# The opening of a recurrent-attention and feed-forward kernel: other engines for the first inverses, another order, eight banks

### Which function is being tuned?

```python
# r, k, v, w, a, b: (4, 8, 768, 40); float32 throughout
for t in range(S):
    y[:, :, t] = np.einsum('bhd,bhde->bhe', rt, state)
    Sa = np.einsum('bhde,bhe->bhd', state, at)
    state_decay = state * wt[:, :, None, :] - np.einsum('bhd,bhe->bhde', Sa, bt)
    state = state_decay + np.einsum('bhd,bhe->bhde', vt, kt)
...
x = y as (3072 tokens, 320)
x = square(max(x @ w_in, 0)) @ w_out                  # 320 -> 2048 -> 320
out = sum over 4 e of p[:, e] * (max(x @ w1[e], 0) @ w2[e])   # 320 -> 1024 -> 320
```

### What does the change do?

GpSimd inverts every duo but the second one (number 1), which VectorE inverts in tiles of its own; before, VectorE had the first one (number 0). In `begin` the third duo's loads and preparation stand ahead of VectorE's inversion, and GpSimd's inversion of the first duo stands right behind the arrival of its blocks. The recurrence and the preparation use all eight banks of PSUM until the end of `begin` and four of them after it (`narrow`). In stage 2 the feed-forward pieces begin two steps later (`LAG`). In the second feed-forward GpSimd's subtraction for each unit of weights is issued in eight parts. The diff, cut to its core:

```diff
@@ -41,6 +41,11 @@
         i = self.first + self.at % self.count
         self.at += 1
         return i
+    def narrow(self, count):
+        self.at = 0
+        self.count = count
     def widen(self, other):
@@ -241,14 +246,16 @@
         HEADS = [(x * NP + q, x, q) for x in range(2) for q in range(NP)]
         N_CHUNKS = 2 * NJ
-        LAG = 5
+        LAG = 7
         N_PIECES = 4 * NG
+        UNIT_PARTS = 8
         CHUNKS_INV = [(1, 5), (5, 9), (9, 13), (13, 17), (17, 21), (21, 24), (24, 27), (27, 31)]
         def nothing(*_):
             pass
-        def order(load_decays=nothing, load_keys=nothing, load_last=nothing, scan=nothing, reciprocal=nothing,
+        def order(narrow=nothing, load_decays=nothing, load_keys=nothing, load_last=nothing, scan=nothing, reciprocal=nothing,
                   scale=nothing, turn_kb=nothing, scores=nothing, save_blocks=nothing, lanes=nothing, own=nothing,
                   invert=nothing, save=nothing, bring=nothing, corner_first=nothing, corner_last=nothing,
                   right_sides=nothing, solve=nothing, update=nothing, attend=nothing, output=nothing,
@@ -304,66 +314,67 @@
                 scan(1, 0)
                 reciprocal(1, 0, 0)
                 scores(0, 1)
+                load_keys(1, 1)
                 save_blocks(0)
                 lanes(0)
-                load_keys(1, 1)
                 load_last(0)
+                own(0)
+                all_parts(0)
                 reciprocal(1, 0, 1)
                 scale(1, 0)
                 turn_kb(1, 0)
                 scan(1, 1)
                 reciprocal(1, 1, 0)
                 scores(1, 0)
+                load_keys(2, 0)
                 reciprocal(1, 1, 1)
                 scale(1, 1)
                 turn_kb(1, 1)
+                scan(2, 0)
+                reciprocal(2, 0, 0)
                 scores(1, 1)
+                load_keys(2, 1)
                 save_blocks(1)
                 lanes(1)
-                for x in range(2):
-                    load_decays(2, x)
-                    load_keys(2, x)
-                own(0)
-                all_parts(0)
-                own(1)
-                all_parts(1)
-                save(0)
-                bring(0)
+                load_last(1)
                 for g in range(2):
                     load_raw(g)
-                scan(2, 0)
-                reciprocal(2, 0, 0)
                 reciprocal(2, 0, 1)
                 scale(2, 0)
-                corner_first(0)
                 turn_kb(2, 0)
-                corner_last(0)
                 scan(2, 1)
                 reciprocal(2, 1, 0)
                 scores(2, 0)
+                reciprocal(2, 1, 1)
+                scale(2, 1)
+                turn_kb(2, 1)
+                own(1)
+                invert(1, 0)
+                scores(2, 1)
+                save_blocks(2)
+                for part in range(1, len(CHUNKS_INV)):
+                    invert(1, part)
+                save(0)
+                lanes(2)
+                bring(0)
+                own(2)
+                all_parts(2)
+                corner_first(0)
+                corner_last(0)
                 right_sides(0, 0)
-                reciprocal(2, 1, 1)
-                load_last(1)
                 solve(0, 0)
-                scale(2, 1)
                 update(0, 0)
-                turn_kb(2, 1)
                 attend(0, 0)
                 save(1)
-                scores(2, 1)
+                output(0, 0)
                 bring(1)
-                output(0, 0)
-                save_blocks(2)
                 store_y(0, 0)
+                right_sides(0, 1)
                 split_up(0)
                 split_down(0)
-                right_sides(0, 1)
                 corner_first(1)
-                lanes(2)
                 solve(0, 1)
                 corner_last(1)
-                own(2)
-                all_parts(2)
                 update(0, 1)
                 right_sides(1, 0)
                 attend(0, 1)
@@ -378,39 +389,41 @@
                 attend(1, 0)
                 split_up(1)
                 split_down(1)
+                save(2)
                 output(1, 0)
                 store_y(1, 0)
                 scan(3, 0)
                 reciprocal(3, 0, 0)
                 right_sides(1, 1)
+                bring(2)
+                corner_first(2)
+                solve(1, 1)
+                corner_last(2)
                 reciprocal(3, 0, 1)
                 scale(3, 0)
-                solve(1, 1)
-                save(2)
-                scan(3, 1)
                 update(1, 1)
                 turn_kb(3, 0)
+                attend(1, 1)
+                scan(3, 1)
                 reciprocal(3, 1, 0)
-                attend(1, 1)
-                bring(2)
+                output(1, 1)
+                store_y(1, 1)
+                for x in range(2):
+                    load_decays(4, x)
+                load_x(0)
                 scores(3, 0)
                 reciprocal(3, 1, 1)
-                output(1, 1)
-                store_y(1, 1)
                 scale(3, 1)
-                corner_first(2)
                 turn_kb(3, 1)
-                load_x(0)
-                corner_last(2)
                 scores(3, 1)
+                for x in range(2):
+                    load_keys(4, x)
                 save_blocks(3)
-                for x in range(2):
-                    load_decays(4, x)
-                    load_keys(4, x)
                 lanes(3)
                 own(3)
                 for part in range(2):
                     invert(3, part)
+                narrow()
             def stage(j):
                 ahead = j + 2 < NJ
@@ -784,13 +804,18 @@
                                   stop=n == 2 * UNITS - 1 and m == 1, skip_group_check=True)
                 t.then_inc(down_b, 1)
+            def narrow():
+                banks_u.free.update({i: free for i, free in banks_a.free.items() if i >= 4})
+                banks_a.narrow(4)
             def end_a():
                 pe.drain().then_inc(ended_a, 1)
-                banks_u.free.update(banks_a.free)
+                banks_u.free.update({i: banks_a.free[i] for i in range(4)})
                 banks_u.widen(banks_a)
             pe.wait_ge(const_loaded, 16)
-            order(turn_kb=turn_kb, scores=scores, corner_first=corner_first, corner_last=corner_last,
+            order(narrow=narrow, turn_kb=turn_kb, scores=scores, corner_first=corner_first, corner_last=corner_last,
                   right_sides=right_sides, solve=solve, update=update, attend=attend, output=output, up=up, down=down,
                   end_a=end_a)
@@ -941,7 +966,7 @@
                 i = banks_u.take()
                 dve.wait_ge(rl_b, at + 1)
                 if at == 0:
-                    dve.wait_ge(inv_saved, 64)
+                    dve.wait_ge(inv_saved, 128)
                 dve.scalar_tensor_tensor(out=GF[at % 2][:, :], in0=bank[i][:, :], scalar=0.0, in1=RL[at % 2][:, :],
                                          op0=ALU.max, op1=ALU.mult).then_inc(gf_b, 1)
                 dve.wait_ge(gf_b, at + 1)
@@ -967,30 +992,33 @@
                 dve.wait_ge(dve_steps, done)
             def own(j):
-                if j:
+                if j != 1:
                     return
-                dve.wait_ge(lanes_first, 32)
+                dve.wait_ge(lanes_second, 32)
                 for half in range(2):
-                    step(dve.tensor_copy(LU0[own_rows(half), :, :], LN0[own_rows(half), half:HALF:2, :]))
+                    step(dve.tensor_copy(LU1[own_rows(half), :, :], LN1[own_rows(half), half:HALF:2, :]))
             def invert(j, part):
-                if j:
+                if j != 1:
                     return
                 for r in range(*CHUNKS_INV[part]):
                     n_s, n_t = (r + 1) // 2, HALF - 1 - r
                     if n_t == 0:
                         continue
-                    prod = PROD0[:, 0:n_s * n_t].rearrange("p (s t) -> p s t", t=n_t)
-                    step(dve.tensor_tensor(prod, LN0[:, r:r + 1, r + 1:HALF].broadcast_to([128, n_s, n_t]),
-                                           LU0[:, 0:n_s, r:r + 1].broadcast_to([128, n_s, n_t]), ALU.mult))
...
@@ -1265,17 +1296,17 @@
             def own(j):
-                if j == 0:
+                if j == 1:
                     return
-                pool.wait_ge(lanes_in, 32 * j)
-                if j >= 2:
-                    pool.wait_ge(inv_saved, 64 * j)
+                pool.wait_ge(lanes_in, 32 * (by_pool(j) + 1))
+                if j:
+                    pool.wait_ge(inv_saved, 64 * (1 if j == 2 else j))
                 for half in range(2):
                     step(pool.tensor_copy(LU[own_rows(half), :, :], LN[own_rows(half), half:HALF:2, :]))
             def invert(j, part):
-                if j == 0:
+                if j == 1:
                     return
                 for r in range(*CHUNKS_INV[part]):
```

(78 more changed lines are left out.)

### What did one profiled run look like?

One profiled execution on the slowest core, in us unless ns is written; L12 is line 12 of the kernel. 1 busy time (PEld: TensorE's weight loads), 2 busy tenths in 40 slices (PEclk: granted clock), 3 DMA queues, 4 the chain that ended last, 5 costly groups with the idle time before them and its releaser, 6 DMA issues.

```text
span 1531.1 us, 37390 instructions
## 1 busy us (share of the span) xinstructions
PE 1388.8 (91%) x16320; PEld 1195.3 (78%) x16320; DVE 782.5 (51%) x1137; ACT 486.1 (32%) x861; POOL 397.7 (26%) x731
## 2 busy tenths in 40 slices
PE   3187879899898989999979999999999999999999
PEld 2176757777777877778767899899899998899898
DVE  7836637767767677554565543333333333333333
ACT  1032334444544544455554312121121212121111
POOL 0525447548448356440010101010010101010000
PEclk9996689999999989999999999999999999999999
DMA  5545554764754846542533301001010101000011
GB/s 145 120 107 123 140 135 103 177 159 113 194 139 119 198 115 149 140 123 68 159 116 120 126 6 38 1 1 38 1 39 0 39 1 38 1 1 1 1 48 56
DMA packets 143718, 130.06 MB, mean 85 GB/s; under 512 B 98628, under 2 KB 113988, under 8 KB 142532
## 3 DMA queue, kind: packets, MB, share of 16 engines
q1 hardware_dynamic: 111364, 92.93, 23.2%
q10 hardware_dynamic: 32192, 34.74, 8.6%
HBM read 107.19 MB, written 20.45 MB: 83 GB/s over the span
## 4 chain that ended last, share of the span: by engine, by line
PE 72%; DVE 11%; issue 5%; DMA 4%; POOL 4%; ACT 3%; SPq 2%; ACTq 0%; DVEq 0%; POOLq 0%
PE bank L739 31%; PE bank L747 21%; PE bank L779 6%; DVE CI L845 2%; POOL LU L1287 2%; PE bank L783 2%; POOL PROD L1285 2%; PE bank L573 1%; PE bank L711 1%; PE bank L560 1%; DMA LN<-blocks_scratch 1%; PE bank L716 1%; DVE KBT L856 1%; PE bank L676 1%; ACT GH L1182 1%
## 5 line engine op out<-in xcount | busy, mean ns | idle before, releaser
L747 PE MATMUL bank<-UC,HH 128*128 128x320 f32 x1536 | 345.6, 309 | 1.4 <-DVE X L1029 1.4
L1241 ACT ACTIVATE HH<-bank 128x512 fp32r<-128x512 f32 x192 | 114.1, 598 | 523.6 <-PE bank L739 523.6
L739 PE MATMUL bank<-XC_hi,UC 128*128 128x512 f32 x768 | 270.4, 392 | 1.2 <-DVE HL L1054 1.2
L1054 DVE SCALAR_TENSOR_TENSOR HL<-bank,HH 128x512 fp32r<-128x512 f32 x192 | 132.0, 691 | 254.6 <-ACT HH L1241 254.4
L747 PEld LDWEIGHTS bank<-UC,HH 128*128 128x128 f32 x1536 | 258.6, 188 | 3.8 <-DVE X L1029 1.8
L747 PE MATMUL bank<-UC,HL 128*128 128x320 f32 x768 | 237.0, 309 | 0.0
L1303 POOL TENSOR_TENSOR UC<-RAWC,UC 128x2816 fp32r<-128x2816 f32 x8 | 50.1, 6258 | 657.8 <-ACT UC L1209 657.8
L1033 DVE SCALAR_TENSOR_TENSOR X<-bank,P,X 128x320 f32<-128x320 f32 x168 | 92.5, 551 | 171.5 <-PE bank L747 171.5
L739 PEld LDWEIGHTS bank<-XC_hi,UC 128*128 128x128 f32 x768 | 144.1, 188 | 32.5 <-DVE HL L1054 1.5
L739 PE MATMUL bank<-XB_hi,U1B 128*128 128x512 f32 x384 | 148.8, 428 | 22.7 <-DVE XB_lo L937 15.3
L1287 POOL TENSOR_TENSOR LU<-LU,PROD 128x30 f32<-128x30 f32 (+4 forms) x330 | 161.1, 488 | 25.8
(11 more groups left out here) (112 smaller groups left out, 2571.4 us busy)
## 6 DMA issues: line engine op xcount, KB each, us to landing
U1R<-in_wb ACTq DMA_DIRECT2D x46, 384.0 KB, 3.3
U2R<-in_wb ACTq DMA_DIRECT2D x46, 320.0 KB, 3.8
RAWC<-in_wc SPq DMA_DIRECT2D x8, 1408.0 KB, 6.2
KBT<-in_kb SPq DMA_DIRECT2D x24, 416.0 KB
RV<-in_rv SPq DMA_DIRECT2D x12, 832.0 KB
VU<-in_vn SPq DMA_DIRECT2D x12, 640.0 KB
LN<-blocks_scratch SPq DMA_DIRECT2D x24, 256.0 KB, 4.0
CT<-in_w SPq DMA_DIRECT2D x24, 211.2 KB
```

The lines of the kernel that those rows point to most:

```text
L739: t = pe.matmul(bank[i][:, :], lhs, rhs, start=n == 0, stop=n == len(pairs) - 1)
L747: t = pe.matmul(bank[i][:, 0:DM], g[:, f, cols], wt, start=f == 0 and n == 0, stop=f == n_f - 1 and n == 2)
L1054: dve.scalar_tensor_tensor(out=HL[step % 2][:, f, :], in0=bank[i][:, :], scalar=0.0, in1=HH[step % 2][:, f, :].bitcast(F32), op0=ALU.max, ...
L1241: act.activation(HH[step % 2][:, f, :], bank[i][:, :], ACT.Relu).then_inc(hh_c, 1)
```

### How long did it take before?

| | before |
|---|---|
| time, median of 3 (us) | 1530.26 (1528.13 to 1536.26) |
| the profiled execution's time / its span (us) | 1532.89 / 1531.1 |
| TensorE busy (us, share of the span) | 1388.8 (91%) |
| VectorE busy | 782.5 (51%) |
| ScalarE busy | 486.1 (32%) |
| GpSimd busy | 397.7 (26%) |
| TensorE's mean granted clock | 0.967 |

### Did it help?

New time over old: 1.0116, so slower.

| | before | changed |
|---|---|---|
| time, median of 4 (us) | 1530.12 | 1551.06 (1548.87 to 1553.24) |
| the profiled execution's time / its span (us) | 1532.89 / 1531.1 | 1553.24 / 1551.4 |
| TensorE busy (us) | 1388.8 | 1393.4 |
| GpSimd busy (us) | 397.7 | 413.3 |
| TensorE's mean granted clock | 0.967 | 0.963 |

The change made the kernel slower: by the medians 20.9 us, and as a ratio 1.0116 with a 95% interval of 1.0080 to 1.0152, which is 12 to 23 us.

What follows compares the result with a forecast made beforehand. The prediction took the opening's serial chain, up to about 210 us, to bound the kernel. A fourth inverse 22 us earlier, less 7 us for two later feed-forward pieces, gave 15 us gained: 1515 us, range 1503 to 1526.

Steps and rivals of the forecast that it cites:

- What bounds the kernel: Opening, up to about 210 us: bound by its serial chain, not by TensorE's total work.
- only gaps closed in the opening are worth time: Whole kernel: TensorE is busy 91% of the span, so time is gained only by closing gaps in the opening.
- When the inverses are computed: Opening: GpSimd inverts the first duo from 33 to 65 us, the third from about 70 to 102; VectorE's second ends near 79.
- the third some 37 us earlier: Opening: the third duo's inverse comes some 37 us earlier, those of the first two when they came before.
- takes the wait for the third inverse out of the fourth duo's preparation: Fourth duo's preparation: the 10.54 us gap before its last scores goes, as the third inverse comes earlier.
- The 22 us of the fourth inverse: End of the opening: the fourth duo's inverse, stored at 204.17 us before, comes near 182, about 22 us earlier.
- The 17 us: Fourth duo's blocks come off about 17 us earlier: the 10.54 us gap and 5 to 7 us of third-duo work go.
- a shorter fetch of its blocks: Fourth duo: the fetch that took 11.57 us stands with less traffic ahead of it, some 5 us gained.
- The later feed-forward at 7 us: Two feed-forward pieces move behind TensorE's waiting: 16 matmuls of 428 ns, 7 us given back.
- The unit subtraction at zero: Second feed-forward: splitting GpSimd's long unit subtraction is priced at zero, since TensorE is full there.
- The strongest way to slower: Opening: clock held at 0.62 for 40 us longer, first duo's updates 10 us late; about 1545 us; slower had chance 0.05.

### Why was the prediction wrong?

The prediction was 1515 us (1503 to 1526), faster by 15; the kernel took 1551.06, slower by 20.9. The main cause of the measured outcome is two placements that have nothing to do with which engine inverts what. One is the feed-forward's start two steps later (`LAG`): with that alone put back the changed kernel took 1532.54 us, 18.5 less (15 by the ratios to the kernel before). The other is the third duo's corner product ahead of the solve of chunk (1,1): with the fetch and the corner products back behind that chunk alone it took 1538.84 us, 12.2 less (8 by the ratios). With both back it took 1520.73, where the kernel before took 1528.14.

- **What bounds the kernel.** The prediction had the opening bound by its serial chain up to about 210 us. That holds in the main: TensorE was busy 29.9 of the 40 us from 120 us before and 21.2 after, the update of chunk (1,1) came 18.5 us later and the fourth duo's inversion 8.9 us later, and the kernel gained 12.2 us when that wait was taken out. But "only gaps closed in the opening are worth time" was wrong: 7.4 us of the loss through the later start of the feed-forward are idle time of TensorE after 760 us.
- **When the inverses are computed.** This part held to about a microsecond: the first duo on GpSimd from 33 to 65 us (32.93 to about 66), the third from 70 to 102 (72.34 to 101.35), VectorE's inversion of the second done near 79 us (78.15).
- **The step that failed.** The prediction went from "the third some 37 us earlier" to "takes the wait for the third inverse out of the fourth duo's preparation". It took the end of the computing for the arrival. The inverse was ready at 101.35 us, its store was issued at 124.79, took 13.03 us to land behind the loads, and the fetch was complete at 143.6, about where it was before (147.6). And in the new list its consumer stood ahead of the solve of chunk (1,1), so the recurrence stopped, with VectorE idle for 18.66 us ahead of that chunk's update, where before only the preparation of the fourth duo had stood, for 10.54. The diff showed both: the place of `save(2)` behind the loads and of `corner_first(2)` ahead of `solve(1, 1)`. With the store and the fetch alone moved ahead of the loads the kernel took 1540.80 us, and 9.66 us of idle time still stood ahead of the update; with the fetch and its consumer alone put back behind the chunk it was 1.72 us.
- **The 22 us of the fourth inverse.** The prediction had the fourth duo's inverse 22 us earlier: 17 us through the preparation, freed of the 10.54 us wait and of the third duo's work between the first updates, and some 5 us through a shorter fetch of its blocks. The fetch did take 4.26 us for 11.57. The 17 us did not come, even without the late store's wait. With the corner products behind the recurrence the fourth duo's last scores were masked at 154.61 us, against 155.04 before: the recurrence of the first two duos ran no faster, with its updates at 90.69, 109.04 and 119.46 us after and 90.94, 108.03 and 118.06 before, though the third duo's preparation no longer stood between them. So moving that work away gained nothing there; most likely it had stood in TensorE's waits, which no run tests. With both placements back, the fourth inverse came 2.8 us earlier, not 22, and the kernel was 7.4 us faster than before; about half of that lies behind 760 us and not in the opening.
- **The later feed-forward at 7 us.** The prediction took back 7 us for two feed-forward pieces that move behind `stage(2)`, as 16 matmuls of 428 ns. The term was mis-sized twice. As work the two pieces are about 3.6 us, half of what was priced: the 428 ns of a matmul overlap with the next one, and the changed kernel's chain has 8 of them in 1.83 us. As an effect the later start cost 18.5 us. With only the side work after the stages shifted by the same two pieces the kernel took 1540.31 us, 10.7 less by the medians and 5 by the ratios: TensorE's wait there for VectorE's splitting of the down weights (U2B) fell from 16.6 to 7.4 us, and its idle time after 760 us from 21.4 to 14.5. In the kernel before, with nothing else changed, the later start cost 12 to 14 us. The 15.3 us wait for the split x inside the stages did go with it, but waits for the scaled keys and for the masked products came up there in its place: 9.2 and 10.9 us from 240 to 760 us, against 2.0 and 3.3 with the old start (11.4 and 11.3 us in the kernel before with the later start).
- **The unit subtraction at zero.** The prediction gave nothing for the splitting of GpSimd's long subtraction into eight parts. With the subtraction whole again and nothing else changed the kernel took 1549.99 us, within the scatter of 1551.06. That holds for the sum, but not for the reason given: TensorE was not full when the first unit came, since a VectorE instruction of 0.29 us had stretched to 5.62 us beside GpSimd's 6.14, and TensorE had waited for it, 6.2 us, in the kernel before. With the later start of the feed-forward the whole subtraction met another VectorE instruction, which took 6.39 us and kept TensorE waiting for only 1.4; this fits that putting it back cost nothing here. With the old start part of the 7.4 us gain may be the 6.2 us wait; the split was not tried alone there.
- **The strongest way to slower.** The prediction named 1545 us through a low clock and late first updates. The size was near, the mechanism was not what happened: the first update came at 90.69 us, as before. The clock did stay at 0.62 from 120 to 160 us, as before, and then at 0.66 to 200 us where it had been 0.78. With both placements put back it was 0.67 and 0.82 in these two stretches, so the low clock went with the waiting. How much of the loss it was by itself is open.

Open too is what part of the later start's cost beyond the tail is the two pieces, the stages' new waits and the clock; TensorE was idle for 6.8 us more up to 760 us. And none of the parts of the change that are left in the gain of 7.4 us (the exchange of engines, the eight banks, the eight parts) was tried by itself.

### What carries over to other kernels?

A result counts from when its consumer can run, not from when it is computed: follow it through the queue that stores it, the traffic ahead of it and the place of its consumer in the order, and look for what stands directly behind that consumer. Where two schedules are counted from different origins, as here the weight splits from the first piece and the side work from the last stage, changing how many steps lie between them shifts one against the other, far from the place of the edit. Price a group of pipelined matmuls by its extent in the chain of waits, not by the mean duration of one.

### What did the runs show of the hardware?

- The second half (128 KB) of a store issued right behind 3.1 MB of loads on the same queue took 13.03 us to land, and 1.73 us without them (the sizes from the profile's table of DMA issues).
- One VectorE instruction with two inputs in SBUF took 5.62 us in place of 0.29 beside a 6.14 us GpSimd instruction, and another 6.39 us in place of 0.96 beside one of 6.26; with GpSimd's work in eight parts the longest of the first form was 1.0 us.
- A matmul of 512 columns, whose own duration reads 389 to 428 ns, occupied TensorE for 0.23 us at a granted clock of 1.00: 32 of them stood in 7.3 us of the chain of waits.
